# Gate of the first MLP as max(h, min(q², 1)), squared on ScalarE, with the halves of h moved forward in VectorE's order

## The chip, the cores and the metric

The kernel runs on one core of one Trainium2 chip. The metric is the device time of one execution in microseconds (us). The kernel before takes 1042.42 us, the median of 3 runs (1041.10 to 1042.68).

## The reference

The input x is 2 x 3008 x 256. Its Fourier transform over the sequence and over the columns is taken, and the real part kept. The 6016 rows of the result go through a first MLP (w_in 256 x 2048, w_out 2048 x 256) and its result through a second one of the same sizes:

```
h = x @ w_in
g = np.where(pos, h, np.where(neg, 0.0, (h + beta) ** 2 / (4.0 * beta)))   # beta 1, pos h >= 1, neg h <= -1
x = g @ w_out
h = x @ w_in2
g = np.maximum(0.01 * h, h)
out = g @ w_out2
```

All numbers are float32. With q = max(0, (h + 1)/2) the first gate can be written as min(q, 1) * max(h, q), and also as max(h, min(q², 1)): below -1 both q and q² are 0, between -1 and 1 q² is never smaller than h, and from 1 on min(q², 1) is 1, which is not larger than h.

## The kernel before, in words

The row dimension is cut into 12 tiles of 512 rows (the last of them used in part), the inner dimension of 2048 into 16 blocks of 128. One block of one tile is a unit; there are 192. Every unit passes through the engines in a pipeline that is written out by hand: each engine has its own function `slot(g, j)`, and slot g handles a different unit in each step of the pipeline. Slots 0 to 36 are written out, then a hardware loop of 9 passes over 16 slots follows, that is 144 slots (37 to 180), and the rest is written out again. Each product is three matmuls of high and low parts (`_hi`, `_lo`), so every activation is split in two before it goes to TensorE.

One slot, engine by engine:

- TensorE (PE): `hidden2` (second MLP's hidden product into p_h2, 6 matmuls of 512 columns), `sum1` (first MLP's output product of unit g-3 into p_y1a and p_y1b, four matmuls that read g1_hi and then two that read g1_lo), `sum2` (second MLP's output product, 12 matmuls of 256 columns), at some slots `next_tile` (the transform of the next tile), and `hidden1` (first MLP's hidden product into p_eo, 6 matmuls of 256 columns). Up to slot 19 the order is another: `hidden1`, then pieces of the first transform stage or of the folding of the weights, then `sum1`.
- VectorE (DVE): e_full (even half of unit g-1's hidden values, from p_eo), top (max of h and q for unit g-2), g1_lo of unit g-3, the two halves of h for unit g-1 (sum and difference of e_full and the odd half in p_eo), the maximum of the second MLP (unit g-19), and the gate (min(q, 1) times top, unit g-2). At some slots: the split of the next tile (`split_x1`), of the first MLP's sum (y1_lo), the folding of z, the splits of the second MLP's weights (`split_w2`).
- ScalarE (ACT): `upper` (q = relu(h/2 + 1/2), unit g-2), g1_hi of unit g-3, the leaky part 0.01 h of the second MLP, g2_hi, and beside them copies and splits.
- GpSimd (POOL): g2_lo of unit g-20, one subtraction per slot. It first waits for the semaphore g1_lo_done of the same slot and so starts when VectorE has finished g1_lo.

An engine runs its slot in the order of the code. What the steps of the prediction touch: p_eo is one buffer from slot 19 on, so `hidden1(g)` waits until the halves of h of unit g-1 are done (h1_done); `sum1` waits for g1_hi_done and then for g1_lo_done; `hidden1` of the first block of a tile waits for `split_x1` on ScalarE (x1_hi_done) and on VectorE (x1_lo_done); VectorE's e_full waits for eo_done, which `hidden1` raises at its end; `hidden2` waits for g2_done, which VectorE's maximum raises. In the trace every matmul has line L394, since a helper records them all; they are told apart by their tiles.

Of the kernel before, what the change touches and what calls it, by code (L numbers as in the profile page):

```python
# [8 lines left out]
ALU = mybir.AluOpType  # L9
# [29 lines left out]
def fft_mlp_mlp(nc, x, w_in1, w_out1, w_in2, w_out2, f47, twid, coltf, out):  # L39
# [5 lines left out]
    with ctx:  # L45
# [6 lines left out]
        def sem(name):  # L52
            return ctx.enter_context(nc.semaphore(name))
# [64 lines left out]
        x1_hi_done, x1_lo_done = sem("x1_hi_done"), sem("x1_lo_done")  # L118
        r_done, r_out, xm_in, e_done = sem("r_done"), sem("r_out"), sem("xm_in"), sem("e_done")
        eo_done, h1_done, a1_done = sem("eo_done"), sem("h1_done"), sem("a1_done")  # L120
        top_done, g1_done, leak_done, g2_done = sem("top_done"), sem("g1_done"), sem("leak_done"), sem("g2_done")
        g1_hi_done, g1_lo_done, b1_done = sem("g1_hi_done"), sem("g1_lo_done"), sem("b1_done")
        y1_hi_done, y1_lo_done = sem("y1_hi_done"), sem("y1_lo_done")
        a2_done, g2_hi_done, g2_lo_done, b2_done = (sem("a2_done"), sem("g2_hi_done"), sem("g2_lo_done"),
# [56 lines left out]
        def eo_bank(n):  # L181

            return p_h2 if n < LAG_A2 and n % 2 == 1 else p_eo
# [178 lines left out]
        @block.gpsimd  # L362
        def _(pool):
            for b in range(1, NCH, 2):
                nc.gpsimd.memset(x_raw[b][R1:P, :, :], 0.0).then_inc(x_pad[1], 1)

            def split_g2(l2, j):
                w = cols2(l2)
                pool.wait_ge(g2_hi_done, l2 + 1 + FB * j)
                if l2 > 1:  # L370
                    pool.wait_ge(b2_done, l2 - 1 + FB * j)
                nc.gpsimd.tensor_tensor(g2_lo[l2 % 2][:, 0:w], g2[l2 % 2][:, 0:w], f32(g2_hi[l2 % 2][:, 0:w]),  # L372
                                        ALU.subtract).then_inc(g2_lo_done, 1)

            def slot(g, j):
                l, l2 = g - LAG_B1, g - LAG_B2
                if 0 <= l2 < UNITS:
                    if l < UNITS:
                        pool.wait_ge(g1_lo_done, l + 1 + FB * j)
                    split_g2(l2, j)  # L380

            for g in range(LOOP0):
                slot(g, 0)
            with pool.Fori(0, LOOPS) as j:
                for g in range(LOOP0, LOOP0 + FB):
                    slot(g, j)
            for g in range(LOOP0 + FB * LOOPS, SLOTS):
                slot(g, 0)
# [212 lines left out]
        def _(act):  # L601
# [64 lines left out]
            def split_g1(l, j):  # L666
                act.wait_ge(g1_done, l + 1 + FB * j)
                if l > 1:
                    act.wait_ge(b1_done, l - 1 + FB * j)
                nc.scalar.copy(g1_hi[l % 2][:], h1[l % 4][:]).then_inc(g1_hi_done, 1)  # L670

            def upper(m, j):

                act.wait_ge(h1_done, m + 1 + FB * j)
                if m > 1:
                    act.wait_ge(g1_done, m - 1 + FB * j)
                nc.scalar.activation(a1[m % 2][:], h1[m % 4][:], ACT.Relu, bias=half[:],  # L677
                                     scale=0.5).then_inc(a1_done, 1)

            def leaky(n2, j):  # L680

# [13 lines left out]
            def slot(g, j):  # L695

                m, l, n2 = g - 2, g - LAG_B1, g - LAG_A2
                if 0 <= m < UNITS:
                    upper(m, j)
                if 0 <= l < UNITS:  # L700
                    split_g1(l, j)
                if g % FB == 0 and 0 < g < UNITS:
                    split_x1(g // FB + j, False)
                if g % FB == 4 and g >= LAG_B2 + FB:
                    tile = g // FB - 2
                    act.wait_ge(b2_done, FB * (tile + 1 + j))
                    if tile > 0:
                        act.wait_ge(y_written, 64 * (tile + j))
                    nc.scalar.copy(y_out[:, 0:2, :].rearrange("p r d -> p (r d)"), p_y2[0][:]).then_inc(y2_act, 1)
                if 0 <= n2 < UNITS:  # L710
                    leaky(n2, j)
                if g % FB == 2 and FB < g < UNITS + FB:
                    tile = g // FB - 1
                    act.wait_ge(b1_done, FB * (tile + 1 + j))
                    if tile > 0:
                        act.wait_ge(a2_done, FB * (tile + j))
                    for d in range(2):
                        nc.scalar.copy(y1_hi[:, d, :], p_y1[d][:]).then_inc(y1_hi_done, 1)  # L718
                if g % FB == 12 and g < UNITS - FB:
                    copy_r(g // FB + 1 + j)  # L720
                if 0 <= n2 < UNITS:
                    split_g2(n2, j)
                if half_tile(g, 7, 10) is not None:
                    q = half_tile(g, 7, 10)
                    edge(2 * (g // FB + 1) + q + 2 * j, q, g // FB + 1 + j)
                if batch1_chunk(g, 4) is not None:
                    copy_stage1(batch1_chunk(g, 4))
                if g - 1 in FOLD_SLOT:
                    fold_out(*FOLD_SLOT[g - 1])
                if g in WO_SLOT:  # L730
                    split_wo(WO_SLOT[g])
                if w2_job(g) is not None:
                    split_w2(w2_job(g))
# [11 lines left out]
        def _(dve):  # L745
# [66 lines left out]
            def slot(g, j):  # L812

                n, m, l, n2, l2 = g - 1, g - 2, g - LAG_B1, g - LAG_A2, g - LAG_B2
                h, f = h1[n % 4], n % FB
                if 0 <= n < UNITS:
                    if f == 0:
                        dve.wait_ge(xm_in, 16 * (n // FB) + 16 + 16 * j)
                    if n < FB and f % 4 == 0:
                        dve.wait_ge(m_in[f // 4], 16)  # L820
                    dve.wait_ge(eo_done, n + 1 + FB * j)
                    nc.vector.scalar_tensor_tensor(e_full[n % 2][:], xm[:], w1m[:, f:f + 1], eo_bank(n)[:, 0:PAIRS],  # L822
                                                   ALU.mult, ALU.add).then_inc(e_done, 1)
                if 0 <= m < UNITS:
                    dve.wait_ge(a1_done, m + 1 + FB * j)
                    nc.vector.tensor_tensor(h1[m % 4][:], h1[m % 4][:], a1[m % 2][:], ALU.max).then_inc(top_done, 1)  # L826
                if 0 <= l < UNITS:
                    split_g1(l, j)
                if g % FB == 0 and 0 < g < UNITS:
                    split_x1(g // FB + j)  # L830
                if g % FB == 4 and g >= LAG_B2 + FB:
                    tile = g // FB - 2
                    dve.wait_ge(b2_done, FB * (tile + 1 + j))
                    if tile > 0:
                        dve.wait_ge(y_written, 64 * (tile + j))
                    nc.vector.tensor_copy(y_out[:, 2:4, :].rearrange("p r d -> p (r d)"), p_y2[1][:]).then_inc(y2_dve, 1)
                if 0 <= n < UNITS:
                    dve.wait_ge(e_done, n + 1 + FB * j)
                    nc.vector.tensor_tensor(h[:, 0:PAIRS], e_full[n % 2][:], eo_bank(n)[:, PAIRS:ROWS], ALU.add)
                    nc.vector.tensor_tensor(h[:, ROWS - 1:PAIRS - 1:-1], e_full[n % 2][:], eo_bank(n)[:, PAIRS:ROWS],  # L840
                                            ALU.subtract).then_inc(h1_done, 1)
                if 0 <= n2 < UNITS:
                    maximum(n2, j)
                if 0 <= m < UNITS:
                    dve.wait_ge(top_done, m + 1 + FB * j)
                    nc.vector.scalar_tensor_tensor(h1[m % 4][:], a1[m % 2][:], 1.0, h1[m % 4][:], ALU.min,  # L846
                                                   ALU.mult).then_inc(g1_done, 1)
                if g % FB == 2 and FB < g < UNITS + FB:
                    tile = g // FB - 1
                    for d in range(2):  # L850
                        dve.wait_ge(y1_hi_done, 2 * (tile + j) + d + 1)
                        nc.vector.tensor_tensor(y1_lo[:, d, :], p_y1[d][:], f32(y1_hi[:, d, :]),
                                                ALU.subtract).then_inc(y1_lo_done, 1)
                if half_tile(g, 7, 10) is not None:
                    q = half_tile(g, 7, 10)
                    fold_z(2 * (g // FB + 1) + q + 2 * j, q, g // FB + 1 + j)
                if g - 1 in FOLD_SLOT:
                    fold_out(*FOLD_SLOT[g - 1])
                if g in WO_SLOT:
                    split_wo(WO_SLOT[g])  # L860
                for part in range(2):
                    if w2_job(g - part) is not None:
                        split_w2(w2_job(g - part), part)
# [52 lines left out]
```

## Time and profile before

| | busy us | share of the span | instructions |
|---|---|---|---|
| TensorE matmuls (PE) | 1019.6 | 98% | 6056 |
| VectorE (DVE) | 778.5 | 75% | 1486 |
| ScalarE (ACT) | 518.1 | 50% | 920 |
| GpSimd (POOL) | 250.5 | 24% | 200 |

The profiled execution took 1044.41 us, and its span from the first to the last instruction is 1042.6 us; so 1.8 us lie outside the span. The mean granted TensorE clock is 0.99. The chain of work that ended last is 96% TensorE, 2% VectorE, 1% DMA and 1% ScalarE. Busy shares are means over stages: the loop is dense, and what is not busy on TensorE lies in the first 120 us and the last 20.

### The profile page before, as it was taken

What the parts mean: (1) busy time and instruction counts of PE and PEld (TensorE: products, weight loads), DVE (VectorE), ACT (ScalarE), POOL (GpSimd) and SP (SyncE); (2) the same over time, 40 slices, a digit from 0 to 9 for tenths busy, and PEclk for the clock granted to TensorE, in tenths of its full rate; (3) what the DMA queues carried; (4) which work ended last, traced back from release to release, by engine and by line L of the source; (5) the groups of instructions that cost most, each with busy time, mean ns of one, the idle gap of its engine ahead of it and who ended that gap; (6) DMA issues with size and microseconds to landing.
All of it is one profiled execution on the core that took longest, in us unless ns stands there. A gap on an engine that the chain in (4) does not pass through costs nothing.

```text
span 1042.6 us, 17908 instructions
## 1 busy us (share of the span) xinstructions
PE 1019.6 (98%) x6056; PEld 888.9 (85%) x6056; DVE 778.5 (75%) x1486; ACT 518.1 (50%) x920; POOL 250.5 (24%) x200
## 2 busy tenths in 40 slices
PE   7799899999999999999999999999999999999997
PEld 3576788888888888888888888888888888888897
DVE  1599788877877877877877877877887787787631
ACT  3365555544545544544544544554544554454443
POOL 1000122222222222222222222222222222222243
PEclk9799999999999999999999999999999999999999
DMA  9852220100100100100010010010010020000000
GB/s 282 242 170 71 87 61 6 51 2 6 51 0 1 46 9 0 26 29 0 15 40 0 5 48 0 5 50 0 5 50 0 5 50 0 5 21 1 1 21 19
DMA packets 25099, 38.62 MB, mean 37 GB/s; under 512 B 3327, under 2 KB 16522, under 8 KB 25070
## 3 DMA queue, kind: packets, MB, share of 16 engines
q1 hardware_dynamic: 25070, 38.25, 13.2%
q8 instruction: 16, 0.26, 0.1%
q14 instruction: 13, 0.11, 0.0%
HBM read 25.76 MB, written 12.47 MB: 37 GB/s over the span
## 4 chain that ended last, share of the span: by engine, by line
PE 96%; DVE 2%; DMA 1%; ACT 1%; issue 0%; SPq 0%; ACTq 0%
PE p_h L394 25%; PE p_y2a L394 14%; PE p_y2b L394 14%; PE p_eo L394 13%; PE p_y1a L394 13%; PE p_y1b L394 13%; PE p_so L394 2%; PE p_se L394 1%; DMA wo_raw<-w_out 0%; DMA x_raw<-x 0%; DVE g_lo L803 0%; DVE h L826 0%; ACT s L618 0%; DVE h L846 0%; DVE wo_lo L772 0%
## 5 line engine op out<-in xcount | busy, mean ns | idle before, releaser
L372 POOL TENSOR_TENSOR g_lo<-g,g_hi 128x512 fp32r<-128x512 f32 (+1 forms) x192 | 246.7, 1285 | 785.6 <-DVE g_lo L803 759.3
L686 ACT ACTIVATE g<-p_h 128x512 f32<-128x512 f32 (+1 forms) x184 | 109.8, 597 | 261.3 <-PE p_h L394 261.3
L822 DVE SCALAR_TENSOR_TENSOR e_full<-xm,w1m,p_eo 128x256 f32<-128x256 f32 x183 | 87.8, 480 | 180.1 <-PE p_eo L394 179.8
L693 ACT CAST g_hi<-g 128x512 fp32r<-128x512 f32 (+1 forms) x192 | 118.7, 618 | 185.2 <-DVE g L809 185.2
L846 DVE SCALAR_TENSOR_TENSOR h<-a,h 128x512 f32<-128x512 f32 x192 | 159.2, 829 | 0.0
L677 ACT ACTIVATE a<-h,half 128x512 f32<-128x512 f32 x192 | 138.3, 720 | 15.7 <-DVE h L840 15.7
L394 PE MATMUL p_h<-y_hi,wi_hi 128*128 128x512 f32 (+1 forms) x368 | 144.6, 393 | 0.8 <-ACT y_hi L718 0.8
L394 PE MATMUL p_h<-y_hi,wi_lo 128*128 128x512 f32 (+1 forms) x368 | 144.2, 392 | 0.0
L394 PE MATMUL p_h<-y_lo,wi_hi 128*128 128x512 f32 (+1 forms) x368 | 142.9, 393 | 0.0
L809 DVE TENSOR_TENSOR g<-p_h,g 128x512 f32<-128x512 f32 (+1 forms) x184 | 125.1, 680 | 18.4 <-ACT g L686 18.4
L826 DVE TENSOR_TENSOR h<-h,a 128x512 f32<-128x512 f32 x192 | 131.3, 684 | 1.8 <-ACT a L677 1.8
L803 DVE TENSOR_TENSOR g_lo<-h,g_hi 128x512 fp32r<-128x512 f32 x192 | 131.4, 684 | 0.7 <-ACT g_hi L670 0.7
L670 ACT CAST g_hi<-h 128x512 fp32r<-128x512 f32 x192 | 116.0, 604 | 0.0
L394 PE MATMUL p_y2a<-wo_hi,g_hi 128*128 128x256 f32 x384 | 99.9, 282 | 0.5 <-ACT g_hi L693 0.5
L394 PE MATMUL p_y2b<-wo_hi,g_hi 128*128 128x256 f32 (+1 forms) x384 | 99.8, 281 | 0.0
L394 PE MATMUL p_y2b<-wo_lo,g_hi 128*128 128x256 f32 (+1 forms) x384 | 99.5, 282 | 0.0
L394 PE MATMUL p_y2a<-wo_lo,g_hi 128*128 128x256 f32 x384 | 99.2, 280 | 0.0
L394 PEld LDWEIGHTS p_h<-y_hi,wi_lo 128*128 128x128 f32 x368 | 69.2, 188 | 15.2
L394 PE MATMUL p_y1a<-g_hi,wo_hi 128*128 128x512 f32 x192 | 80.2, 418 | 0.0
L394 PEld LDWEIGHTS p_y2a<-wo_hi,g_hi 128*128 128x128 f32 x384 | 72.0, 187 | 9.2 <-ACT g_hi L693 0.7
L394 PEld LDWEIGHTS p_y2a<-wo_lo,g_hi 128*128 128x128 f32 x384 | 72.2, 188 | 8.5
L394 PE MATMUL p_y2a<-wo_hi,g_lo 128*128 128x256 f32 x384 | 77.6, 284 | 0.0
(118 smaller groups left out, 2127.2 us busy)
## 6 DMA issues: line engine op xcount, KB each, us to landing
stage_scratch<-s SPq DMA_DIRECT2D x16, 384.0 KB, 4.1
z<-stage_scratch SPq DMA_DIRECT2D x24, 256.0 KB, 3.6
out<-y_out SPq DMA_DIRECT2D x46, 128.0 KB, 2.3
x_raw<-x SPq DMA_DIRECT2D x16, 320.0 KB
tw<-twid SPq DMA_DIRECT2D x24, 128.0 KB, 3.3
wi_raw<-w_in SPq DMA_DIRECT2D x4, 512.0 KB, 5.8
wo_raw<-w_out SPq DMA_DIRECT2D x4, 512.0 KB, 9.7
wraw<-w_in SPq DMA_DIRECT2D x4, 512.0 KB, 4.4
```

The lines of the kernel that those rows point to most:

```text
L372: nc.gpsimd.tensor_tensor(g2_lo[l2 % 2][:, 0:w], g2[l2 % 2][:, 0:w], f32(g2_hi[l2 % 2][:, 0:w]), ALU.subtract).then_inc(g2_lo_done, 1)
L394: return nc.tensor.matmul(ps, lhsT, rhs, start=start, stop=stop, skip_group_check=skip)
L670: nc.scalar.copy(g1_hi[l % 2][:], h1[l % 4][:]).then_inc(g1_hi_done, 1)
L677: nc.scalar.activation(a1[m % 2][:], h1[m % 4][:], ACT.Relu, bias=half[:], scale=0.5).then_inc(a1_done, 1)
L686: nc.scalar.mul(g2[n2 % 2][:, 0:w], h2_bank(n2)[:, 0:w], 0.01).then_inc(leak_done, 1)
L693: nc.scalar.copy(g2_hi[n2 % 2][:, 0:w], g2[n2 % 2][:, 0:w]).then_inc(g2_hi_done, 1)
L803: nc.vector.tensor_tensor(g1_lo[l % 2][:], h1[l % 4][:], f32(g1_hi[l % 2][:]), ALU.subtract).then_inc(g1_lo_done, 1)
L809: nc.vector.tensor_tensor(g2[n2 % 2][:, 0:w], h2_bank(n2)[:, 0:w], g2[n2 % 2][:, 0:w], ALU.max).then_inc(g2_done, 1)
L822: nc.vector.scalar_tensor_tensor(e_full[n % 2][:], xm[:], w1m[:, f:f + 1], eo_bank(n)[:, 0:PAIRS], ALU.mult, ALU.add).then_inc(e_done, 1)
L826: nc.vector.tensor_tensor(h1[m % 4][:], h1[m % 4][:], a1[m % 2][:], ALU.max).then_inc(top_done, 1)
L846: nc.vector.scalar_tensor_tensor(h1[m % 4][:], a1[m % 2][:], 1.0, h1[m % 4][:], ALU.min, ALU.mult).then_inc(g1_done, 1)
```

## The change

The gate is written as max(h, min(q², 1)). ScalarE gets one more instruction per unit, the square of q, in place in the buffer a1, after g1_hi in its slot. VectorE loses top, and its gate becomes the one instruction min-then-max; it stands after g1_lo and before the maximum of the second MLP, where it stood at the end. The two halves of h stand directly behind e_full, with their wait for e_done, and so ahead of g1_lo and of the gate. GpSimd's subtraction waits for eo_done of unit g-1 where it waited for g1_lo_done of unit g-3.

```
--- before.py
+++ after.py
...
             def slot(g, j):
-                l, l2 = g - LAG_B1, g - LAG_B2
+                n, l2 = g - 1, g - LAG_B2
                 if 0 <= l2 < UNITS:
-                    if l < UNITS:
-                        pool.wait_ge(g1_lo_done, l + 1 + FB * j)
+                    if n < UNITS:
+                        pool.wait_ge(eo_done, n + 1 + FB * j)
                     split_g2(l2, j)
...
                 nc.scalar.activation(a1[m % 2][:], h1[m % 4][:], ACT.Relu, bias=half[:],
-                                     scale=0.5).then_inc(a1_done, 1)
+                                     scale=0.5).then_inc(q1_done, 1)
+
+            def square(m, j):
+                act.wait_ge(q1_done, m + 1 + FB * j)
+                nc.scalar.activation(a1[m % 2][:], a1[m % 2][:], ACT.Square).then_inc(a1_done, 1)
...
                 if 0 <= l < UNITS:
                     split_g1(l, j)
+                if 0 <= m < UNITS:
+                    square(m, j)
...
-                if 0 <= m < UNITS:
-                    dve.wait_ge(a1_done, m + 1 + FB * j)
-                    nc.vector.tensor_tensor(h1[m % 4][:], h1[m % 4][:], a1[m % 2][:], ALU.max).then_inc(top_done, 1)
+                if 0 <= n < UNITS:
+                    dve.wait_ge(e_done, n + 1 + FB * j)
+                    nc.vector.tensor_tensor(h[:, 0:PAIRS], e_full[n % 2][:], eo_bank(n)[:, PAIRS:ROWS], ALU.add)
+                    nc.vector.tensor_tensor(h[:, ROWS - 1:PAIRS - 1:-1], e_full[n % 2][:], eo_bank(n)[:, PAIRS:ROWS],
+                                            ALU.subtract).then_inc(h1_done, 1)
                 if 0 <= l < UNITS:
                     split_g1(l, j)
                 if g % FB == 0 and 0 < g < UNITS:
                     split_x1(g // FB + j)
+                if 0 <= m < UNITS:
+                    dve.wait_ge(a1_done, m + 1 + FB * j)
+                    nc.vector.scalar_tensor_tensor(h1[m % 4][:], a1[m % 2][:], 1.0, h1[m % 4][:], ALU.min,
+                                                   ALU.max).then_inc(g1_done, 1)
...
-                if 0 <= n < UNITS:
-                    dve.wait_ge(e_done, n + 1 + FB * j)
-                    nc.vector.tensor_tensor(h[:, 0:PAIRS], e_full[n % 2][:], eo_bank(n)[:, PAIRS:ROWS], ALU.add)
-                    nc.vector.tensor_tensor(h[:, ROWS - 1:PAIRS - 1:-1], e_full[n % 2][:], eo_bank(n)[:, PAIRS:ROWS],
-                                            ALU.subtract).then_inc(h1_done, 1)
                 if 0 <= n2 < UNITS:
                     maximum(n2, j)
-                if 0 <= m < UNITS:
-                    dve.wait_ge(top_done, m + 1 + FB * j)
-                    nc.vector.scalar_tensor_tensor(h1[m % 4][:], a1[m % 2][:], 1.0, h1[m % 4][:], ALU.min,
-                                                   ALU.mult).then_inc(g1_done, 1)
```

One slot of the loop on VectorE, before (h is h1, a is a1, g is g2; the first g_lo is g1_lo):

```order
L822 SCALAR_TENSOR_TENSOR e_full<-xm,w1m,p_eo 128x256 [waits eo_done]
L826 TENSOR_TENSOR h_1<-h_1,a_1 128x512 [waits a1_done]
L803 TENSOR_TENSOR g_lo<-h_0,g_hi 128x512 [waits b1_done,g1_hi_done]
L839 TENSOR_TENSOR h_2<-e_full,p_eo 128x256 [waits e_done]
L840 TENSOR_TENSOR h_2<-e_full,p_eo 128x256
L808 REGISTER_ALU
L809 TENSOR_TENSOR g_0<-p_h,g_0 128x512 [waits leak_done]
L846 SCALAR_TENSOR_TENSOR h_1<-a_1,h_1 128x512 [waits top_done]
```

The same slot now:

```order
L828 SCALAR_TENSOR_TENSOR e_full<-xm,w1m,p_eo 128x256 [waits eo_done]
L832 TENSOR_TENSOR h_2<-e_full,p_eo 128x256 [waits e_done]
L833 TENSOR_TENSOR h_2<-e_full,p_eo 128x256
L809 TENSOR_TENSOR g_lo<-h_0,g_hi 128x512 [waits b1_done,g1_hi_done]
L841 SCALAR_TENSOR_TENSOR h_1<-a_1,h_1 128x512 [waits a1_done]
L814 REGISTER_ALU
L815 TENSOR_TENSOR g_0<-p_h,g_0 128x512 [waits leak_done]
```

Between e_full and g_lo stood top; now the two halves of h stand there, the first of them with a wait for the instruction just ahead of it. The gate L841 stands between g_lo and the maximum.

Two slots of the loop on GpSimd, before (g is g2, g_lo is g2_lo; the register instruction carries the first wait):

```order
L369 REGISTER_ALU [waits g1_lo_done]
L372 TENSOR_TENSOR g_lo<-g_0,g_hi 128x512 [waits b2_done,g2_hi_done]
L379 REGISTER_ALU
L369 REGISTER_ALU [waits g1_lo_done]
L372 TENSOR_TENSOR g_lo<-g_1,g_hi 128x512 [waits b2_done,g2_hi_done]
```

The same two slots now:

```order
L369 REGISTER_ALU [waits eo_done]
L372 TENSOR_TENSOR g_lo<-g_0,g_hi 128x512 [waits b2_done,g2_hi_done]
L379 REGISTER_ALU
L369 REGISTER_ALU [waits eo_done]
L372 TENSOR_TENSOR g_lo<-g_1,g_hi 128x512 [waits b2_done,g2_hi_done]
```

The subtraction is released by the same event as VectorE's e_full, no longer by the end of g1_lo.

## Rows read from the trace of the kernel before

**Rows 1.** Windows, loop; us, busy PE, PEld, DVE, ACT, POOL, clock, DMA share, GB/s:
```profile
460.00:540.00 80.00, 80.00 (x494) 71.41 (x494) 62.84 (x122) 40.20 (x72) 20.11 (x17) 1.00 0.07 18
```

**Rows 2.** Timeline of DVE, one loop slot; start us, us, engine, line, operation:
```profile
503.22 0.48 DVE L822 SCALAR_TENSOR_TENSOR e_full<-xm,w1m,p_eo 128x256 f32<-128x256 f32 x1 [0.72 <-PE p_eo L394]
...
504.22 0.69 DVE L803 TENSOR_TENSOR g_lo<-h,g_hi 128x512 fp32r<-128x512 f32 x1
...
504.82 0.41 DVE L839 TENSOR_TENSOR h<-e_full,p_eo 128x256 f32<-128x256 f32 x1
...
505.49 0.68 DVE L809 TENSOR_TENSOR g<-p_h,g 128x512 f32<-128x512 f32 x1
...
506.09 0.89 DVE L846 SCALAR_TENSOR_TENSOR h<-a,h 128x512 f32<-128x512 f32 x1
```

**Rows 3.** Timeline of PE, PEld and POOL, the same loop slot:
```profile
502.90 0.28 PE L394 MATMUL p_eo<-xo_hi,w1o_lo 128*128 128x256 f32 x1
...
505.12 0.19 PEld L394 LDWEIGHTS p_y1a<-g_lo,wo_hi 128*128 128x128 f32 x1
505.13 1.31 POOL L372 TENSOR_TENSOR g_lo<-g,g_hi 128x512 fp32r<-128x512 f32 x1 [3.63 <-DVE g_lo L803]
...
507.83 0.28 PE L394 MATMUL p_eo<-xo_hi,w1o_lo 128*128 128x256 f32 x1
```

**Rows 4.** Timeline of DVE, first unit: half of h behind its wait for e_full:
```profile
43.44 0.48 DVE L822 SCALAR_TENSOR_TENSOR e_full<-xm,w1m,p_eo 128x256 f32<-128x256 f32 x1 [1.08 <-PE p_eo L394]
...
43.96 0.42 DVE L839 TENSOR_TENSOR h<-e_full,p_eo 128x256 f32<-128x256 f32 x1
```

**Rows 5.** Timeline of DVE, a gate with no POOL instruction beside it:
```profile
501.82 0.68 DVE L846 SCALAR_TENSOR_TENSOR h<-a,h 128x512 f32<-128x512 f32 x1
```

**Rows 6.** Timeline of a slot ahead of the loop where g1_lo came late:
```profile
135.80 0.69 DVE L803 TENSOR_TENSOR g_lo<-h,g_hi 128x512 fp32r<-128x512 f32 x1
...
135.86 0.40 PE L394 MATMUL p_y1a<-g_hi,wo_lo 128*128 128x512 f32 x1
...
136.33 0.39 PE L394 MATMUL p_y1b<-g_hi,wo_lo 128*128 128x512 f32 x1
...
136.54 0.19 PEld L394 LDWEIGHTS p_y1a<-g_lo,wo_hi 128*128 128x128 f32 x1 [0.25 <-DVE g_lo L803]
...
136.56 1.29 POOL L372 TENSOR_TENSOR g_lo<-g,g_hi 128x512 fp32r<-128x512 f32 x1 [3.99 <-DVE g_lo L803]
...
136.88 0.40 PE L394 MATMUL p_y1b<-g_lo,wo_hi 128*128 128x512 f32 x1
```

**Rows 7.** Timeline of ACT, loop slot: g2_hi, q, g1_hi:
```profile
506.20 0.62 ACT L693 CAST g_hi<-g 128x512 fp32r<-128x512 f32 x1 [0.99 <-DVE g L809]
...
506.73 0.72 ACT L677 ACTIVATE a<-h,half 128x512 f32<-128x512 f32 x1
...
507.35 0.60 ACT L670 CAST g_hi<-h 128x512 fp32r<-128x512 f32 x1
```

**Rows 8.** Timeline of PE, start of the second tile, slot 16:
```profile
93.82 0.39 PE L394 MATMUL p_y1b<-g_lo,wo_hi 128*128 128x512 f32 x1
94.89 0.36 PE L394 MATMUL p_eo<-xe_hi,w1e_hi 128*128 128x256 f32 x1 [0.68 <-ACT xo_hi L655]
...
96.45 0.39 PE L394 MATMUL p_eo<-xe_lo,w1e_hi 128*128 128x256 f32 x1 [1.09 <-DVE xo_lo L790]
```

**Rows 9.** Windows, two stretches behind TensorE's waits, columns as in Rows 1:
```profile
97.10:100.20 3.10, 3.10 (x10) 2.52 (x10) 3.10 (x7) 2.17 (x3) 0.00 (x0) 0.50 0.50 145
...
110.90:114.00 3.10, 3.08 (x10) 2.77 (x11) 2.07 (x4) 2.50 (x4) 0.00 (x0) 0.50 0.47 161
```

**Rows 10.** Timeline of DVE and PE, slot 19:
```profile
108.53 0.47 DVE L822 SCALAR_TENSOR_TENSOR e_full<-xm,w1m,p_eo 128x256 f32<-128x256 f32 x1
...
110.92 0.58 PE L394 MATMUL p_eo<-xe_hi,w1e_hi 128*128 128x256 f32 x1 [2.35 <-DVE h L840]
```

**Rows 11.** Timeline of DVE, a split of the second MLP's weights, slot 23:
```profile
134.19 0.69 DVE L778 TENSOR_TENSOR wi_lo<-wraw,wi_hi 128x512 fp32r<-128x512 f32 x1 [0.41 <-ACT wi_hi L662]
```

More of the change, by code:

```diff
@@ L120, in fft_mlp_mlp @@
         eo_done, h1_done, a1_done = sem("eo_done"), sem("h1_done"), sem("a1_done")
-        top_done, g1_done, leak_done, g2_done = sem("top_done"), sem("g1_done"), sem("leak_done"), sem("g2_done")
+        q1_done, g1_done, leak_done, g2_done = sem("q1_done"), sem("g1_done"), sem("leak_done"), sem("g2_done")
         g1_hi_done, g1_lo_done, b1_done = sem("g1_hi_done"), sem("g1_lo_done"), sem("b1_done")
```

## The prediction

> **What bounds the kernel now.** I read the busy totals first, then windows by stage, then TensorE's waits, then the timelines of one loop slot and of the first 140 us. In the loop TensorE is busy all 80.00 of 80.00 us at granted clock 1.00, while VectorE has 62.84, ScalarE 40.20 and GpSimd 20.11 [rows 1]. So in the 144 loop slots work taken off VectorE gives nothing back by itself, and the question there is only whether a wait of TensorE comes up that was covered. TensorE loses time ahead of the loop: at slot 16 it waits for the split of the second tile [rows 8], at slot 19 for the halves of h [rows 10], and behind each wait 3.1 us run at clock 0.50, the lower level of 1.2 GHz [rows 9]. VectorE is behind in that stretch, so it is there that its relief counts.
>
> **The change, part by part.** All times are differences against the profiled execution (1044.41 us, span 1042.6); they are then laid on the median of the runs, 1042.42, which is 2.0 below that execution. "e" is the start of e_full in a slot.
>
> *VectorE's saving.* Top goes: e_full and top together hold the queue 1.00 us (503.22 to 504.22 in [rows 2]), a following 128x512 instruction starts 0.60 later (505.49 to 506.09), so top is 0.60 of it. The gate stays one instruction. 192 times 0.60 is 115 us, all of it beside a full TensorE except in the head.
>
> *The head, slot 16.* Between the matmuls at 93.82 and 96.45 lie three steps, which would take 0.23, 0.12 and 0.12 us at the full clock (a step of 512 columns is 0.23, half of 135.86 to 136.33 in [rows 6], and one of 256 half of that); they take 2.63, so 2.16 is lost. Then 3.1 us at half the clock lose about 1.5. With 0.60 less per slot over some 15 slots VectorE is no longer behind, ScalarE gets h sooner, and split_x1 then needs only TensorE's own last hidden product; but on VectorE the halves stand ahead of it, and 0.2 to 0.3 us of waiting stay. Gain 3.4 us.
>
> *The head, slot 19.* TensorE starts at 110.92, 0.05 after the second half of h ends. That half stands behind e_full at 108.53, top and g1_lo. Now: 0.52 from e_full to the first half [rows 4], 0.33 to the second (half of 504.82 to 505.49, [rows 2]), 0.41 for it: it ends at 109.79 and not at 110.87. Gain 1.1. Whether the low clock behind this wait goes too I can't tell; about 1.3 us of the wait stay (108.57 to 109.84), so I take half of the 1.5, 0.7. Together the head gives 5.2 us, bounds 3.5 and 6.5.
>
> *The loop: g1_lo later.* g1_lo started at e + 1.00. Now it stands behind e_full with its wait (0.52, [rows 4]) and the two halves (504.82 to 505.49, 0.67): e + 1.19. It would end at e + 1.88 instead of e + 1.69.
>
> *The loop: GpSimd beside it.* The subtraction is released by eo_done. The last matmul of p_eo ends at 503.18 and e_full starts 0.04 later; in the loop GpSimd needs 0.22 from release to start (504.91 to 505.13, [rows 2, 3]), so it starts at e + 0.18 and, 1.30 long, ends at e + 1.48. g1_lo starts 0.29 before that end. What this costs is seen in the gate, which like g1_lo reads two operands from SBUF: with no GpSimd instruction beside it 0.68 [rows 5]; started at 506.09 with GpSimd running until 506.44, that is 0.35 to go, 0.89 [rows 2, 3]. It lost 0.21 of the 0.35, so 0.14 is free. For g1_lo that makes 0.15, and an end at e + 2.03, 0.34 later than before. The halves and the maximum read one operand from PSUM and took 0.41 and 0.68 beside the same instruction, unslowed; I cost e_full, which is built likewise, at nothing. No row shows e_full beside GpSimd: the upper bound is that it is held as the gate was (rival 4).
>
> The Trainium skill (SBUF — State Buffer, section "SBUF: two separate sides") calls the shared pair of ports "an exclusive lock", held for the whole instruction, and names VectorE instructions with two SBUF inputs as those that are shut out. The rows agree that such an instruction suffers and one with a PSUM operand doesn't; they don't show the whole rest as lost (0.21 of 0.35). By that rule g1_lo would lose 0.29, by the row 0.15.
>
> *The loop: how late is too late.* g1_lo ended at 504.91 and the weight load ahead of its first matmul started at 505.12 [rows 2, 3]. After a late g1_lo the load starts 0.05 after its end (136.49 to 136.54, [rows 6]), so 0.16 was to spare. A load 0.21 late (136.54 against 136.33, when the matmul before it starts) made the matmuls late by only 0.08: 136.33 to 136.88 is 0.55, where two steps take 0.47 (135.86 to 136.33). So a further 0.13 is covered, 0.28 or 0.29 in all. 0.34 less 0.28 leaves TensorE waiting 0.06 us in each slot. The wait doesn't go away by itself: the next hidden product, and with it eo_done, e_full and GpSimd's start, all come later by the same amount. Rows are rounded to hundredths, so 0.06 may be 0.03 to 0.09. 144 times 0.06 is 8.6 us (4.3 to 13). Outside the loop GpSimd needs 0.08 from release to start (136.49 to 136.56), it ends 0.14 sooner, and g1_lo's 0.19 is covered.
>
> *Slots 22 to 30.* After a split of the second MLP's weights VectorE waits for ScalarE (0.41 in [rows 11]), which waits for the maximum, by way of g2_hi. The maximum moves from e + 2.27 to e + 1.19 + 0.60 + 0.60 = e + 2.39, so the next e_full comes 0.12 to 0.15 later. In four such slots g1_lo is already at or past the limit [rows 6], so its 0.19 and this 0.14 are paid: 4 times 0.33, 1.3 us.
>
> *ScalarE's square.* No row shows a square; its bounds are the neighbours' steps, 0.53 (g2_hi) and 0.62 (q) [rows 7]. In the loop ScalarE has 40 us of 80 idle [rows 1], and 16 squares take 10 of them. On the way: g2_hi starts with the end of the maximum, now e + 3.1, then 0.53, 0.62 for q, 0.60 for g1_hi and 0.7 for the square: e + 5.6, which is 0.7 into the next slot (502.90 to 507.83, [rows 3], is 4.93 us). The gate that waits for it comes at e + 1.95, so 1.2 us of cover. g1_hi itself isn't delayed, since the square stands behind it. What is queued behind the square's wait (leaky, split_x1) waits for TensorE longer. Cost nothing; without that cover each 0.1 us in the loop would be 14 us.
>
> *What comes sooner.* The halves of h end 1 us earlier, GpSimd 1.7 us earlier; TensorE waited for neither in the loop. The gate is later by nothing that counts: g1_hi needs it a slot later. DMA issues and SyncE's queue don't move, except that xm is loaded when e_full is done, as before.
>
> Sum: -5.2 + 8.6 + 1.3 = +4.7 us; 1042.4 + 4.7 = 1047.1.
>
> **The rivals.**
> 1. *No collision* (chance 0.21). g1_lo is another kind of instruction than the gate, and no row shows one beside GpSimd. If it isn't held, it is only 0.19 late and covered by the 0.28: -5.2 + 1.3 = -3.9, 1038.5 us, faster. The same comes if GpSimd starts 0.06 sooner than I read. Against it: both have the same two operands in SBUF.
> 2. *The two sides cancel* (0.16). With 0.02 to 0.04 us per slot the loop loses 3 to 6 us, as much as the head gives: 1042 us. This is a matter of hundredths, which the rows can't settle.
> 3. *The whole rest of GpSimd's instruction is lost* (0.06): g1_lo loses 0.29, TensorE 0.20 per slot, 29 us: 1067 us. Against it stands the gate's 0.21 of 0.35; for it, that g1_lo's 0.29 isn't the same stretch. The page of the Trainium skill named above (SBUF — State Buffer, "SBUF: two separate sides") would have it so.
> 4. *e_full is held too* (0.03). It would stand still until GpSimd ends at e + 1.48, everything behind it moves by some 1.3 us, and each slot loses about as much: 144 times 1.2, over 1200 us. Against it: the halves, with one operand in PSUM like e_full, weren't slowed.
>
> My forecast, a wait of 0.03 to 0.09 us per slot, has the remaining 0.54. The point from which the sign turns is 0.027 us per slot: 144 times that is the head's 3.9.
>
> **How the numbers follow.** Predicted 1047.1. The likeliest case alone spans 1043.5 to 1052 (head 3.5 to 6.5, loop 5 to 13). The range takes in rivals 1 and 2: 1038 to 1053; outside it lie rivals 3 and 4, the lower edge of rival 1 and a little above, under 2 in 10. What this kernel's times can tell from no change is 0.2%, 2.1 us. Faster: rival 1 with most of its chance and a sliver of rival 2, 0.22. Same: rival 2 and the low end of the forecast, 0.19. Slower: the rest, 0.59.
>
> **What would show it right or wrong.** Right: in the loop the weight load for the first g1_lo matmul has an idle time ended by VectorE's g1_lo, the slot is 4.98 to 5.0 us instead of 4.93, g1_lo takes about 0.83 and not 0.69, the gate takes 0.68 everywhere, GpSimd starts 0.18 behind e_full; at slot 16 TensorE's waits of 0.68 and 1.09 and the stretch at 0.50 are gone. Wrong: g1_lo at 0.69 in the loop (rival 1), near 0.98 (rival 3), e_full longer than 0.48 (rival 4), TensorE waiting in the loop on ScalarE or on the maximum, or the low clock still there behind slot 16.

## The result and the profile after

The changed kernel takes 1054.04 us (median of 4 runs, 1053.95 to 1054.61) against 1042.55 for the kernel before (4 runs): ratio 1.0107, 95% interval 1.0093 to 1.0122. Forecast were 1047.1 and a range of 1038 to 1053. The sign was right; the loss is 11.5 us and not 4.7. The profiled execution took 1054.61 us, its span is 1052.8, 10.2 more than before. The runs of the kernel before, 47 with those beside the experiments, spread from 1041.0 to 1045.6 us, mostly below 1043.1 at a mean granted clock of 0.992 and mostly above at 0.988 to 0.990 (the profiled one had 0.990), and one run of e2_yout_first, 2585.64 us, is left out of its median and ratio.

Windows of the changed kernel, columns as in [rows 1], the loop and then the two stretches of [rows 9]:

```profile
460.00:540.00 80.00, 80.00 (x483) 68.88 (x482) 54.34 (x104) 46.68 (x85) 20.65 (x16) 1.00 0.07 18
...
97.10:100.20 3.10, 3.10 (x15) 2.00 (x14) 3.06 (x7) 2.83 (x5) 0.00 (x0) 1.00 0.64 211
110.90:114.00 3.10, 1.81 (x7) 0.95 (x6) 3.06 (x6) 2.10 (x4) 0.44 (x1) 1.00 0.00 0
```

VectorE has 8.5 us less to do in 80 us, and TensorE gets through 483 matmuls instead of 494, although it still counts as busy all the time (slots longer by 1.2% make 6 of the 11; the rest is that the window lies elsewhere in the tile, since 16 slots hold 496 matmuls in both). The clock of 0.50 is gone from both stretches. In the second one PE is now busy for 1.81 of 3.10: new waits stand there.

One loop slot of VectorE in the changed kernel (the view of [rows 2]; its gate, L841, compares with [rows 5]):

```profile
511.44 0.48 DVE L828 SCALAR_TENSOR_TENSOR e_full<-xm,w1m,p_eo 128x256 f32<-128x256 f32 x1 [1.75 <-PE p_eo L394]
511.96 0.42 DVE L832 TENSOR_TENSOR h<-e_full,p_eo 128x256 f32<-128x256 f32 x1
512.29 0.41 DVE L833 TENSOR_TENSOR h<-e_full,p_eo 128x256 f32<-128x256 f32 x1
512.62 0.85 DVE L809 TENSOR_TENSOR g_lo<-h,g_hi 128x512 fp32r<-128x512 f32 x1
513.40 0.68 DVE L841 SCALAR_TENSOR_TENSOR h<-a,h 128x512 f32<-128x512 f32 x1
514.00 0.68 DVE L815 TENSOR_TENSOR g<-p_h,g 128x512 f32<-128x512 f32 x1
```

GpSimd and TensorE's weight loads in the same slot (the view of [rows 3]):

```profile
511.63 1.30 POOL L372 TENSOR_TENSOR g_lo<-g,g_hi 128x512 fp32r<-128x512 f32 x1 [3.69 <-PE p_eo L394]
...
513.53 0.19 PEld L394 LDWEIGHTS p_y1a<-g_lo,wo_hi 128*128 128x128 f32 x1 [0.24 <-DVE g_lo L809]
```

With e for the start of e_full, as in the prediction, GpSimd starts at e + 0.19 and ends at e + 1.49 (512.93). g1_lo starts at e + 1.18 with 0.31 of that to go, takes 0.85 instead of 0.69 and ends at e + 2.03; the weight load follows 0.06 later. That is the forecast's chain, number by number. The gate, now free of GpSimd, takes 0.68. Over the whole kernel the weight loads' waits read, first before, then after (us in total, times, longest):

```profile
PEld p_y1a L394 <- DVE g_lo L803: 0.6, 3, 0.2
```

```profile
PEld p_y1a L394 <- DVE g_lo L809: 37.9, 149, 0.9
PEld p_y2b L394 <- DVE y_out L848: 1.8, 9, 0.2
```

The 37.9 us are idle time of the weight loads, most of which lies beside running matmuls. What TensorE loses is read from the distance between successive e_full in the two traces: 0.05 to 0.07 us in a regular loop slot (0.10 in the first). The second line wasn't in the forecast. Slot 52, VectorE and then the weight loads, where that wait stands:

```profile
276.79 0.84 DVE L809 TENSOR_TENSOR g_lo<-h,g_hi 128x512 fp32r<-128x512 f32 x1
277.56 0.68 DVE L841 SCALAR_TENSOR_TENSOR h<-a,h 128x512 f32<-128x512 f32 x1
278.17 0.67 DVE L848 COPY y_out<-p_y2b 128x512 f32<-128x512 f32 x1
```

```profile
278.89 0.19 PEld L394 LDWEIGHTS p_y2b<-wo_hi,g_hi 128*128 128x128 f32 x1 [0.21 <-DVE y_out L848]
```

Once per tile, in slots 36, 52, 68, ... VectorE copies the finished p_y2b to y_out, and sum2 of the next tile may write p_y2b only then. The copy stood ahead of the gate and now stands behind it. The slot after it begins 0.32 late instead of 0.06.

The account, all from the starts of e_full in the two traces (after less before, us):

| stretch | forecast | measured |
|---|---|---|
| up to slot 13 | 0 | +0.5 |
| head, slots 13 to 21 | -5.2 | -3.5 |
| slots 21 to 37 | +1.3 | +1.4 |
| loop, 126 regular slots | 126 x 0.06 = +7.6 | +7.6 |
| loop, the 9 slots with the y_out copy | 9 x 0.06 = +0.5 | 9 x 0.32 = +2.9 |
| loop, the 9 slots 41, 57, ..., 169 | 9 x 0.06 = +0.5 | 9 x 0.16 = +1.4 |
| behind the loop | 0 | -0.1 |
| sum | +4.7 | +10.2 |

The first line can't be put down to the change: across the profiles below slot 13 begins between 1.7 earlier and 0.7 later than before, 0.95 apart even in two kernels that are alike up to there (e3_gate_only and e10_gate_w2). It goes with a stretch at granted clock 0.50 that ends near 45 us: it is 13.7 us long in six of the twelve profiles, before and changed among them (0.1 earlier to 0.7 later), and 10.2 us in the other six (0.9 to 1.7 earlier). So what a profile says of the head is counted from slot 13, and whole times are compared by medians. The loss by the medians, 11.5, is 1.3 more than the sum; it rests on four runs of the kernel before, and their median lies 1.3 under that of all 47 (1043.86).

### The profile page after: what moved, and what is told of

The parts are those of the page before. It is cut to its first block, busy times and chain, and to the rows that moved or that the text cites. A ratio compares the mean times of both kernels' runs of the same rounds, so it can differ in the third digit from the quotient of the medians.

```text
span 1052.8 us, 17908 instructions
## 1 busy us (share of the span) xinstructions
PE 1030.4 (98%) x6056; PEld 875.5 (83%) x6056; DVE 679.9 (65%) x1294; ACT 618.4 (59%) x1112; POOL 252.1 (24%) x200
## 4 chain that ended last, share of the span: by engine, by line
PE 93%; DVE 4%; ACT 1%; issue 1%; DMA 1%; SPq 0%; ACTq 0%; DVEq 0%
PE p_h L394 23%; PE p_y2b L394 14%; PE p_y1a L394 14%; PE p_y2a L394 14%; PE p_eo L394 13%; PE p_y1b L394 12%; PE p_so L394 2%; PE p_se L394 1%; DVE g_lo L809 1%; DVE h L833 1%; DVE e_full L828 1%; DMA wo_raw<-w_out 0%; DVE h L841 0%; DVE g L815 0%; DMA x_raw<-x 0%
## 5 line engine op out<-in xcount | busy, mean ns | idle before, releaser
L809 DVE TENSOR_TENSOR g_lo<-h,g_hi 128x512 fp32r<-128x512 f32 x192 | 157.4, 820 | 3.5 <-ACT g_hi L670 3.5
L841 DVE SCALAR_TENSOR_TENSOR h<-a,h 128x512 f32<-128x512 f32 x192 | 130.4, 679 | 0.3 <-ACT a L682 0.3
L682 ACT ACTIVATE a<-a 128x512 f32<-128x512 f32 x192 | 120.7, 629 | 0.0
L394 PE MATMUL p_y1a<-g_lo,wo_hi 128*128 128x512 f32 x192 | 87.5, 456 | 0.9 <-DVE g_lo L809 0.5
L832 DVE TENSOR_TENSOR h<-e_full,p_eo 128x256 f32<-128x256 f32 x183 | 77.0, 421 | 6.3
```

The source lines that it names most:

```text
L394: return nc.tensor.matmul(ps, lhsT, rhs, start=start, stop=stop, skip_group_check=skip)
L682: nc.scalar.activation(a1[m % 2][:], a1[m % 2][:], ACT.Square).then_inc(a1_done, 1)
L809: nc.vector.tensor_tensor(g1_lo[l % 2][:], h1[l % 4][:], f32(g1_hi[l % 2][:]), ALU.subtract).then_inc(g1_lo_done, 1)
```

## The experiments

Theory 1 (T1): the loop's loss is GpSimd holding g1_lo (the shared way to SBUF), plus the y_out copy. Theory 2 (T2): the halves ahead of g1_lo cost it by themselves, whoever runs beside them. Ratios are to the kernel before, run beside each (medians 1044.49 us for e1 to e4, 1043.86 for e5 to e8, 1043.72 for e9 and e10); they come from all runs and differ from the quotient of the two medians by up to 0.1%.

**e1_pool_free**: the changed kernel without GpSimd's new wait.

```
-                    if n < UNITS:
-                        pool.wait_ge(eo_done, n + 1 + FB * j)
```

> The changed kernel, but GpSimd's subtraction waits only for g2_hi_done (its wait for eo_done is gone). Theory 1 (the ports): GpSimd then starts when ScalarE has finished g2_hi, some 3.7 us behind e_full, and is done about 0.2 us into the next slot, before g1_lo starts 1.18 us behind e_full. g1_lo takes 0.69 us again instead of 0.845, is only 0.19 us later than in the kernel before, which the spare 0.28 us cover: the regular loop slot is back at 4.93 us and 144 x 0.06 = 8.5 us go; the gate and so the copy of the second MLP's sum into y_out come 0.16 us sooner, which takes 1.4 us off the 0.26 us that TensorE waits for that copy once in 16 slots. 1054.0 - 9.9 = 1044. Theory 2 (order alone: g1_lo is late since the halves of h and their wait stand ahead of it, whatever GpSimd does): the slot stays at 4.98 us and the time at 1054.

Measured: 1042.48 us, ratio 0.9992 (0.9982 to 1.0002); T1 holds. A loop slot of it, VectorE, then GpSimd:

```profile
505.69 0.48 DVE L826 SCALAR_TENSOR_TENSOR e_full<-xm,w1m,p_eo 128x256 f32<-128x256 f32 x1 [1.85 <-PE p_eo L392]
...
506.87 0.69 DVE L807 TENSOR_TENSOR g_lo<-h,g_hi 128x512 fp32r<-128x512 f32 x1
```

```profile
504.57 1.30 POOL L372 TENSOR_TENSOR g_lo<-g,g_hi 128x512 fp32r<-128x512 f32 x1 [2.95 <-ACT g_hi L695]
```

GpSimd starts as soon as g2_hi is there and ends at 505.87, a microsecond ahead of g1_lo. g1_lo stands as late in the order as in the changed kernel (e + 1.18), takes 0.69, and TensorE loses nothing: the regular slots are as long as before (to 0.01). The halves alone are covered in the loop. Ahead of it this kernel loses 2.1 from slot 21 to 37, more than the changed one (1.4): without its wait GpSimd runs beside splits of the second MLP's weights, and one of them (start 119.86, GpSimd from 118.95 to 120.25) took 0.94 instead of 0.69.

**e2_yout_first**: the changed kernel with the copy of y_out back ahead of the gate (its six lines move up, nothing else).

```
+                if g % FB == 4 and g >= LAG_B2 + FB:
...
+                    nc.vector.tensor_copy(y_out[:, 2:4, :].rearrange("p r d -> p (r d)"), p_y2[1][:]).then_inc(y2_dve, 1)
                 if 0 <= m < UNITS:
                     dve.wait_ge(a1_done, m + 1 + FB * j)
```

> The changed kernel, but VectorE's copy of the second MLP's sum into y_out stands ahead of the gate again (one slot in 16). Theory 1: the copy ends 0.6 us sooner, TensorE's wait for it in slot 4 of each tile goes (nine loop slots that are 0.26 us longer than the others, and slot 36), 2.4 us: 1051.6. Theory 2 (these slots are longer because they are the last of the hardware loop's body): they stay 0.26 us longer, 1054.

Measured: 1051.86 us (five runs), ratio 1.0078 (1.0063 to 1.0093), 2.2 less than the changed kernel's 1054.04. In its trace the slots behind the copy lose 0.06 like all others, and the loop loses 9.5 us instead of 11.9. The missed term is settled.

**e3_gate_only**: the kernel before with the new gate and the square alone; halves, gate and GpSimd's wait stay in their old places. VectorE's part of the edit:

```
...
-                    nc.vector.tensor_tensor(h1[m % 4][:], h1[m % 4][:], a1[m % 2][:], ALU.max).then_inc(top_done, 1)
...
-                    dve.wait_ge(top_done, m + 1 + FB * j)
+                    dve.wait_ge(a1_done, m + 1 + FB * j)
...
-                                                   ALU.mult).then_inc(g1_done, 1)
+                                                   ALU.max).then_inc(g1_done, 1)
```

> The kernel before with the gate alone changed: ScalarE squares, VectorE has one operation instead of two, but the halves of h, the gate (last but for the extras) and GpSimd's wait for g1_lo stand where they stood. Theory 1: g1_lo starts 0.40 us behind e_full, GpSimd runs beside the halves and the maximum only, TensorE waits nowhere in the loop: slot 4.93 us. In the head VectorE has 0.60 us less per slot: slots 16 and 19 give about what they gave in the changed kernel, 3 us. 1042.5 - 3 = 1039.5. Theory 2 (ScalarE's square makes the chain through ScalarE too long): TensorE waits for g1_hi or VectorE for the square, over 1045.

Measured: 1039.19 us, ratio 0.9961 (0.9946 to 0.9976): faster than both kernels. The loop slots are equal to before within 0.002 us (one, slot 41, is 0.14 shorter), so ScalarE's 192 squares (0.63 each) cost nothing, as forecast. The gain lies in the head: -4.5 from slot 13 to 21.

**e4_pool_old_wait**: the changed kernel, GpSimd waiting for g1_lo as before.

```
-                    if n < UNITS:
-                        pool.wait_ge(eo_done, n + 1 + FB * j)
+                    if l < UNITS:
+                        pool.wait_ge(g1_lo_done, l + 1 + FB * j)
```

> The changed kernel, but GpSimd's subtraction waits for g1_lo_done as before. Theory 1: released at 1.87 us behind e_full it meets the gate, which began 0.09 us sooner and holds the ports; GpSimd starts or gets on at about 2.46 and ends near 3.76 us behind e_full, where TensorE wanted g2_lo at 3.43: 0.2 to 0.3 us of waiting per slot for g2_lo, 30 to 43 us, while g1_lo is 0.69 us and its wait is gone: 1075 to 1090. Theory 2 (an instruction that began first is not in GpSimd's way): GpSimd ends at 3.39, no wait: 1044.

Measured: 1081.6 us (one run). The gate and GpSimd of one loop slot, then the load that waits for it:

```profile
503.39 0.68 DVE L841 SCALAR_TENSOR_TENSOR h<-a,h 128x512 f32<-128x512 f32 x1
```

```profile
503.69 1.53 POOL L372 TENSOR_TENSOR g_lo<-g,g_hi 128x512 fp32r<-128x512 f32 x1 [3.64 <-DVE g_lo L809]
```

```profile
505.28 0.30 PEld L394 LDWEIGHTS p_y2a<-wo_hi,g_lo 128*128 128x128 f32 x2 [0.18 <-POOL g_lo L372]
```

Here the gate (two operands in SBUF, 503.39 to 504.07) runs when GpSimd begins, and GpSimd takes 1.53 instead of 1.30. It ends at e + 3.62 (e is 501.60), where before it ended at e + 3.22 [rows 2, 3], and sum2 waits for g2_lo: 0.24 in the median slot. With the halves in front the old wait is no way out either; the new one only moves the collision from the gate to g1_lo.

**e5_eo_old_order**: the kernel before with GpSimd's new wait alone.

```
-                    if l < UNITS:
-                        pool.wait_ge(g1_lo_done, l + 1 + FB * j)
+                    if n < UNITS:
+                        pool.wait_ge(eo_done, n + 1 + FB * j)
```

> The kernel before with one edit: GpSimd's subtraction waits for eo_done instead of g1_lo_done. Everything on VectorE and ScalarE is as before. Theory 1 (the shared SBUF ports): GpSimd runs from e + 0.18 to e + 1.48, beside top, which reads two operands from SBUF and would start at e + 0.40. Top loses the rest of GpSimd's instruction but for about 0.13, that is 0.95, and ends at e + 2.03; g1_lo follows at e + 1.95 and ends at e + 2.63 instead of e + 1.69, 0.94 later, of which 0.28 is covered: TensorE waits 0.66 us in each loop slot, 95 us, and some 8 us ahead of the loop: about 1145 us. Theory 2 (the loss comes of the two halves standing ahead of g1_lo, whoever runs beside them): the order is the old one, so nothing changes, 1042 to 1044 us.

Measured: 1157.09 us (one run); T2 is out. A slot of it, VectorE, GpSimd, weight loads:

```profile
525.85 0.48 DVE L822 SCALAR_TENSOR_TENSOR e_full<-xm,w1m,p_eo 128x256 f32<-128x256 f32 x1 [1.99 <-PE p_eo L394]
526.25 1.64 DVE L826 TENSOR_TENSOR h<-h,a 128x512 f32<-128x512 f32 x1
527.80 0.68 DVE L803 TENSOR_TENSOR g_lo<-h,g_hi 128x512 fp32r<-128x512 f32 x1
```

```profile
526.03 1.30 POOL L372 TENSOR_TENSOR g_lo<-g,g_hi 128x512 fp32r<-128x512 f32 x1 [5.18 <-PE p_eo L394]
```

```profile
528.54 0.19 PEld L394 LDWEIGHTS p_y1a<-g_lo,wo_hi 128*128 128x128 f32 x1 [0.84 <-DVE g_lo L803]
```

Top meets GpSimd with 1.08 to go and takes 1.64 instead of 0.68: 0.96 lost. The loop slots are 0.66 longer, the number that the forecast's rule (rest less 0.13) and its cover (0.28) give together; that is 95.7 us over the loop. What the estimate of 1145 missed lies ahead of the loop (10.7, where some 8 were expected) and behind it (6.3).

**e6_free_yout**: e1 and e2 together, both edits as above.

> The changed kernel with GpSimd's wait for eo_done taken out (as in e1_pool_free) and VectorE's copy of y_out put back ahead of the gate (as in e2_yout_first). Theory 1 (the two losses are separate): e1_pool_free's median of 1042.5 less the wait of sum2 that it still shows in the slots congruent 4 modulo 16, about 0.17 in each of 10 tiles, 1.7 us: 1040.8 us. Rival (what e1_pool_free still loses there comes from the halves ahead of g1_lo and not from the copy): 1042.5 us.

Measured: 1041.39 us, ratio 0.9981 (0.9972 to 0.9991), 1.1 under e1_pool_free's, where 1.7 was expected; in the loop's trace the slots behind the copy go from +0.16 to 0.00. The two losses are separate. The change without both gains 0.2%, less than its gate alone: in the profiles it gains 3.6 from slot 13 to 21 (e3_gate_only 4.5) and loses 2.0 from slot 21 to 37 (e3_gate_only 0).

**e7_w2_later**: the changed kernel with most splits of the second MLP's weights a slot later.

```
-W2_SLOT = {15: 0, 17: 1, 19: 2, 21: 3, 23: 4, 25: 5, 27: 6, 29: 7}
+W2_SLOT = {15: 0, 17: 1, 20: 2, 22: 3, 24: 4, 26: 5, 28: 6, 30: 7}
```

> The changed kernel with the pieces 2 to 7 of the second MLP's weights split one slot later (20, 22, 24, 26, 28, 30 instead of 19, 21, 23, 25, 27, 29). The question is what holds slot 20, where TensorE newly loses 1.8 us. Theory 1 (the cast of the weights on ScalarE and their split on VectorE in slot 19 stand ahead of slot 20's e_full and g1_hi): the loss at slot 20 goes down by 1.0 to 1.8 us; some of it may come back in slot 21. Rival (the chain from the maximum through g2_hi to q and g1_hi is long enough alone): slot 20 still loses 1.5 us or more. The loop is the same either way.

Measured: 1051.68 us (one run); from slot 13 to 21 -4.8 instead of -3.5. The waits of slot 20 are gone (0.96 and 0.65, counted from where the next matmul was due), 0.23 comes up at slot 21: theory 1. The time fell by 2.4, but this profile is also 1.7 earlier at slot 13, so 1.3 is what the edit shows.

**e8_gate_only_head**: e3_gate_only with the following in slot 19 (`FIRST_Y1` is 18), directly behind e_full; `split_y1(0)`, the split of the first tile's y1, stood at the end of slot 18, and the halves behind g1_lo; at their old places both are left out.

```
+                if g == FIRST_Y1 + 1:
+                    halves()
+                    split_y1(0)
```

> As e3_gate_only (the kernel before with only the new gate and the square), with one more edit in the head alone: in slot 19 the two halves of h and then the split of the first tile's y1 stand directly behind e_full, where the split of y1 stood at the end of slot 18 and the halves behind g1_lo. Theory 1 (slot 19's wait of 2.4 us is VectorE's backlog ahead of these halves): the wait falls to under 1 us, and the time is 1037.0 to 1038.5 us against e3_gate_only's 1039.2. Rival (the backlog only moves to slot 20, as in the changed kernel): slot 20 loses what slot 19 gains, 1039 us.

Measured: 1039.54 us, ratio 0.9962 (0.9947 to 0.9977), the same as e3_gate_only; the rival held. In its trace slot 19's wait of 2.40 went (0.30 is left), and at slot 20 TensorE now waits 1.24 for g1_hi. Like the changed kernel it has the weight split of slot 19 in that chain.

**e9_gate_head_w2** and **e10_gate_w2**: the later weight splits of e7 put on e8 and on e3.

> e8_gate_only_head with the pieces 2 to 7 of the second MLP's weights split one slot later, as in e7_w2_later. Theory 1 (in e8_gate_only_head slot 20 loses 1.5 us because the weight split of slot 19 stands in its way, as it did in the changed kernel): that loss goes, about 1038 us. Rival (without the halves ahead of g1_lo the chain through the maximum holds slot 20): 1039.5 us, as e8_gate_only_head.

> e3_gate_only with the pieces 2 to 7 of the second MLP's weights split one slot later. Slot 20 loses nothing in e3_gate_only, so theory 1 gives 1039 us, the same as e3_gate_only; if the later split frees VectorE ahead of slot 19's halves, its wait of 2.4 us gets shorter: 1038 us or less.

Measured: e9 1037.82 us, ratio 0.9944 (0.9930 to 0.9957), the best version here, 5.9 us under the kernel before; e10 1038.96, ratio 0.9958 (0.9944 to 0.9972), the same as e3. At slot 20 the wait is 0.30 in e9. Neither the halves in front (e8) nor the later splits (e10) alone give anything that the times show; together they give about 1 us. Windows of e9, columns as in [rows 1]:

```profile
97.10:100.20 3.10, 3.10 (x16) 2.08 (x14) 3.10 (x8) 2.94 (x6) 0.00 (x0) 1.00 0.67 191
110.90:114.00 3.10, 3.10 (x21) 2.82 (x22) 2.47 (x5) 2.10 (x4) 1.30 (x1) 1.00 0.17 60
460.00:540.00 80.00, 80.00 (x495) 71.43 (x494) 52.04 (x105) 48.36 (x88) 20.14 (x17) 1.00 0.07 18
```

The loop does 495 matmuls in 80 us (494 before), with VectorE at 52 of 80 where the changed kernel has 54.

## Why the prediction was wrong

**Right: GpSimd and g1_lo.** "For g1_lo that makes 0.15, and an end at e + 2.03" came out as 0.16 and e + 2.03. The Trainium skill (SBUF — State Buffer, "SBUF: two separate sides") would have the whole rest lost, 0.29; the trace shows 0.16 of 0.31, and 0.96 of 1.08 in e5. The trace agrees that whoever begins first isn't held: in e4 GpSimd was the one that lost, 0.23 of the 0.38 that the gate had to go. Rivals 1, 3 and 4 fall with this, rival 2 with the 0.06.

**Right: 0.06 per slot** as cover less delay. Slots 22 to 30 came out near the sum (+1.3, measured +1.2 from slot 21 to 31) but not as four times 0.33: three of the weight splits cost 0.3 with the slot behind them and two about 0.15. The square cost nothing.

**Wrong: "The gate is later by nothing that counts" and "What comes sooner".** They don't name the copy of y_out and so put it at nothing. I followed the gate and the maximum to those who wait for them and left out the third instruction that the gate overtakes: the copy of y_out, in one slot of 16. It went from behind g1_lo to behind g1_lo and the gate (0.60) with g1_lo itself 0.34 later, and ends 0.05 before a weight load that by then has waited 0.21. The price is 0.26 more in each of 9 slots, 2.3 us; e2 took 2.4 off the loop.

**Too small: slots 41, 57, ...** There GpSimd starts at e + 0.27 (in slot 41 at e + 0.53) and not at e + 0.18, so it is in the way for longer. VectorE, then GpSimd, in slot 153:

```profile
793.24 0.48 DVE L828 SCALAR_TENSOR_TENSOR e_full<-xm,w1m,p_eo 128x256 f32<-128x256 f32 x1 [2.64 <-PE p_eo L394]
...
794.42 0.93 DVE L809 TENSOR_TENSOR g_lo<-h,g_hi 128x512 fp32r<-128x512 f32 x1
```

```profile
793.51 1.29 POOL L372 TENSOR_TENSOR g_lo<-g,g_hi 128x512 fp32r<-128x512 f32 x1 [4.66 <-PE p_eo L394]
```

The rest is 0.38 and 0.25 of it is lost, which is again 0.13 less: 0.9 us over the loop. I had one start for all slots. In these 0.17 us (0.42 in slot 41) and not 0.08 pass on GpSimd's queue between its last wait and the register instruction behind it; why, the traces don't show.

**Mis-sized: the head, -5.2 against -3.5.** The step that failed is "With 0.60 less per slot over some 15 slots VectorE is no longer behind". VectorE's arrears were gone at slot 13 already: it waited there for TensorE before the change too, as a row of before's VectorE that I had not read shows:

```profile
82.90 0.48 DVE L822 SCALAR_TENSOR_TENSOR e_full<-xm,w1m,p_eo 128x256 f32<-128x256 f32 x1 [0.26 <-PE p_eo L394]
```

So the saving counts over three slots and not fifteen, and is 0.48 per slot, since the half behind e_full pays 0.12 for its wait (0.52 between their starts, where the next instruction without a wait followed after 0.40). Three times 0.48 is the 1.45 by which slot 16 lies nearer to slot 13 than before (in slot 13 VectorE waits inside the slot, too, 0.74 before and 0.63 after). From slot 14 to the split of the second tile in slot 16 VectorE has no idle time in either trace, so it is still behind there. TensorE in the changed kernel at slots 16, 19 and 20 (the views of [rows 8] and [rows 10]):

```profile
94.03 0.40 PE L394 MATMUL p_y1b<-g_lo,wo_hi 128*128 128x512 f32 x1
94.63 0.36 PE L394 MATMUL p_eo<-xe_hi,w1e_hi 128*128 128x256 f32 x1 [0.21 <-ACT xo_hi L655]
...
95.67 0.39 PE L394 MATMUL p_eo<-xe_lo,w1e_hi 128*128 128x256 f32 x1 [0.56 <-DVE xo_lo L796]
...
107.50 0.39 PE L394 MATMUL p_eo<-xe_hi,w1e_hi 128*128 128x256 f32 x1 [1.28 <-DVE h L833]
...
109.24 0.40 PE L394 MATMUL p_y1a<-g_lo,wo_hi 128*128 128x512 f32 x1
...
112.03 0.50 PE L394 MATMUL p_y1a<-g_hi,wo_hi 128*128 128x512 f32 x1 [0.81 <-ACT g_hi L670]
...
113.72 0.50 PE L394 MATMUL p_y1a<-g_lo,wo_hi 128*128 128x512 f32 x1 [0.49 <-DVE g_lo L809]
```

Slot 16 still loses 1.2 (1.64 between 94.03 and 95.67, for three steps of 0.47) where I left 0.2 to 0.3: 0.9 of the miss. Its stretch at clock 0.50 gave back the 1.5 that I had put on it (97.04 to 100.68 before, 96.24 to 98.36 after). At slot 19 TensorE stands idle for 1.28, the 1.3 I kept, and the low clock behind it went altogether and not by half: 1.4 from the first matmul of p_eo to the first of g1_lo (110.92 to 114.07 before, 107.50 to 109.24 after) where I took 0.7. Slot 20 is new and costs 1.8: the waits, 0.96 and 0.65 from where the next matmul was due, and 0.11 in the first step behind each. A further 0.3 was gained between slot 13 and slot 16's wait. That is 0.9 - 0.7 + 1.8 - 0.3 = 1.7, the miss. The chain behind slot 20, on ScalarE and then VectorE:

```profile
109.28 0.62 ACT L697 CAST g_hi<-g 128x512 fp32r<-128x512 f32 x1 [1.34 <-DVE g L815]
109.81 1.04 ACT L662 CAST wi_hi<-wraw 128x1024 fp32r<-128x1024 f32 x1
110.76 0.72 ACT L677 ACTIVATE a<-h,half 128x512 f32<-128x512 f32 x1
111.38 0.60 ACT L670 CAST g_hi<-h 128x512 fp32r<-128x512 f32 x1
```

```profile
110.88 1.00 DVE L784 TENSOR_TENSOR wi_lo<-wraw,wi_hi 128x512 fp32r<-128x512 f32 x1 [1.64 <-ACT wi_hi L662]
111.81 0.47 DVE L828 SCALAR_TENSOR_TENSOR e_full<-xm,w1m,p_eo 128x256 f32<-128x256 f32 x1
```

After the maximum (ends 109.24) ScalarE does g2_hi, then the cast of the weights, q and only then g1_hi, on which TensorE waits; VectorE's split of the same weights, which took 1.00 with GpSimd beside it, holds e_full back. Before, the same chain took as long (2.73 from the end of the maximum to that of g1_hi, now 2.74) and was hidden, for two reasons that the traces show. The maximum ended 0.54 behind slot 19's first matmul of p_eo and now ends 1.74 behind it, since TensorE gets the halves sooner; and TensorE, for most of that stretch at clock 0.50, asked for g1_hi 5.0 us behind that matmul and now asks 3.6 us behind it. e7 and e9 take the cast out of it and most of the wait goes.

**The range.** The head at 3.5 and the regular slot at 0.06 both came out within the bounds that the prediction gave them; what the range lacks is a case in which a third instruction is late. (The bounds added up would reach 1053.2, where the prediction has 1052 for the likeliest case.)

**The base.** All differences were read from a profiled execution of 1044.41 us and then laid on 1042.42, the median of three runs. The median of all 47 is 1043.86, and 1043.86 + 10.2 is the time that the changed kernel takes. So 1.5 of the miss, as far as these runs show, lies in the base and not in the mechanism. The copy's 2.3, the head's 1.7 and these 1.5 together carry the time past 1053; without any one of them it would have stayed inside.

## What to carry to other kernels

When an instruction is moved in a queue, list all that it overtakes, in every variant of the slot, the one in sixteen too, and follow each to its waiter; a table of the slot that is usual isn't enough. A saving on an engine counts only from the last place where that engine waited, so look for that place in the trace before multiplying it by slots. Lay differences on the execution they were read from, or on a median of many runs: here three runs put the base 1.5 us off, a third of the forecast loss. Of a change in several parts try the part without side effects alone: here the gate alone gained 0.4% and the moves beside it lost 1.5%.

## What was not expected of the hardware

The loss of a VectorE instruction with two SBUF operands that meets GpSimd came out as the rest of GpSimd's instruction less 0.12 to 0.15 us over a wide span of rests: 0.21 of 0.35 (gate, before), 0.16 of 0.31 and 0.25 of 0.38 (g1_lo, after), 0.31 of 0.46 (the weight split at 110.88, after), 0.96 of 1.08 (top, e5). Beside the same instruction e_full and the halves, which have one operand in PSUM, kept their 0.48 and 0.41. The other way round GpSimd went from 1.30 to 1.53 us when the gate had begun first (e4): 0.23 of the 0.38 that the gate had to go, 0.15 less than the rest.
